# Weight preparation at the boundaries of the passes: who sums the last pair, when each part is rounded, and where the second weights' fetches stand in the queue

**Trace summary.** The page is one execution under the profiler, slowest core; times in us unless marked ns, Lnnn a source line. Parts: engine busy times, 40 slices in busy tenths (PEclk is TensorE's granted clock), DMA queues, the critical chain, the costliest instruction groups (busy, mean ns, idle before and its releaser), DMA issues.

```text
span 1697.3 us, 27992 instructions
## 1 busy us (share of the span) xinstructions
PE 1671.7 (98%) x11361; PEld 1502.7 (89%) x11361; DVE 1044.9 (62%) x1569; ACT 725.2 (43%) x1182; POOL 348.9 (21%) x443
## 2 busy tenths in 40 slices
PE   7899999999999999999999999999999999999999
PEld 7788988898899999999999899999998899999998
DVE  8866656755747555555557655555557766666664
ACT  4555555555535433333334433333435433333332
POOL 6745533643106300000006200000006200000000
PEclk9899999999999999999999999999999999999999
DMA  8233333443213322222224211111112222222221
GB/s 218 79 113 108 108 113 100 118 116 102 70 47 106 123 77 76 75 81 76 79 77 136 85 54 52 50 53 51 56 62 84 103 78 75 79 77 76 79 70 56
DMA packets 129024, 145.86 MB, mean 86 GB/s; under 512 B 47488, under 2 KB 73088, under 8 KB 128896
## 3 DMA queue, kind: packets, MB, share of 16 engines
q1 hardware_dynamic: 79152, 127.95, 23.0%
q10 hardware_dynamic: 49744, 16.13, 3.8%
HBM read 96.86 MB, written 47.19 MB: 85 GB/s over the span
## 4 chain that ended last, share of the span: by engine, by line
PE 91%; DVE 6%; DMA 1%; ACT 1%; issue 1%; SPq 0%; POOL 0%; ACTq 0%; DVEq 0%
PE zw L620 8%; PE zw L622 8%; PE zw L621 8%; PE acc L705 6%; PE xy L620 6%; PE xy L622 6%; PE xy L621 6%; PE acc L707 5%; PE acc L706 5%; PE acc L711 4%; PE acc L712 4%; PE acc L713 4%; PE att L711 4%; PE att L712 4%; PE att L713 4%; PE att L705 2%
## 5 line engine op out<-in xcount | busy, mean ns | idle before, releaser
L1223 DVE TENSOR_TENSOR g_lo<-g_raw,g_hi 128x1024 fp32r<-128x1024 f32 x144 | 198.3, 1380 | 8.6 <-ACT g_raw L928 8.6
L916 ACT COPY x_sum<-xy 128x256 f32<-128x256 f32 x144 | 52.4, 365 | 297.3 <-PE xy L622 297.1
L1190 DVE TENSOR_TENSOR x_sum<-xy,x_sum 128x256 f32<-128x256 f32 x144 | 60.6, 421 | 187.4 <-ACT x_sum L916 187.4
L620 PE MATMUL xy<-xr_hi,w1r_hi 128*128 128x256 f32 x576 | 166.3, 289 | 6.9 <-DVE w1s_lo L1312 3.2
L524 POOL TENSOR_TENSOR w_sum<-w_raw 128x256 f32<-128x256 f32 x16 | 17.4, 1090 | 714.2 <-DMA w_raw<-in_moe_w_in_dram 713.6
L622 PE MATMUL xy<-xr_hi,w1r_lo 128*128 128x256 f32 x576 | 163.7, 284 | 0.0
L621 PE MATMUL xy<-xr_lo,w1r_hi 128*128 128x256 f32 x576 | 163.7, 284 | 0.0
L705 PE MATMUL acc<-g_hi,w_hi 128*128 128x512 f32 x400 | 163.2, 408 | 0.0
L706 PE MATMUL acc<-g_lo,w_hi 128*128 128x512 f32 x400 | 156.7, 392 | 0.0
L707 PE MATMUL acc<-g_hi,w_lo 128*128 128x512 f32 x400 | 156.6, 391 | 0.0
L1214 DVE TENSOR_TENSOR g_raw<-zw,x_sum 128x512 f32<-128x512 f32 x144 | 99.1, 688 | 92.1 <-PE zw L622 92.1
(11 more groups left out here) (212 smaller groups left out, 4846.5 us busy)
## 6 DMA issues: line engine op xcount, KB each, us to landing
partial<-y_stage SPq DMA_DIRECT2D x72, 256.0 KB, 2.1
y_part<-partial SPq DMA_DIRECT2D x18, 1024.0 KB, 5.8
x_raw<-first_layer_t SPq DMA_DIRECT2D x18, 1024.0 KB, 7.7
x_raw<-attended_t SPq DMA_DIRECT2D x10, 1024.0 KB, 8.2
first_layer_t<-y_stage SPq DMA_DIRECT2D x36, 256.0 KB, 2.0
out_dram<-y_stage SPq DMA_DIRECT2D x36, 256.0 KB, 2.0
w_raw<-in_moe_w_in_dram SPq DMA_DIRECT2D x16, 512.0 KB, 4.1
kv_stage<-in_v_dram SPq DMA_DIRECT2D x56, 144.0 KB
```

The source lines that it names most:

```text
L620: nc.tensor.matmul(dst, s_hi[i], m_hi[i], start=first and i == 0, stop=False, skip_group_check=True)
L1223: nc.vector.tensor_tensor(g_lo[:, p], g_raw[:, p % 2], g_hi[:, p].bitcast(fp32), ALU.subtract)\
```

**Timings so far.**

- median of three runs: 1695.6 us
- profiled execution, its own time: 1699.08 us
- its span: 1697.3 us
- mean granted clock of TensorE: 0.995
- PE busy: 1671.7 us (98%)
- DVE (VectorE) busy: 1044.9 us (62%)
- ACT (ScalarE) busy: 725.2 us (43%)
- POOL (GpSimd) busy: 348.9 us (21%)
- chain that ended last: PE 91%, DVE 6%, DMA 1%, ACT 1%

**Computes.**

```python
def _attn_ref(q, k, v):              # B, H, S, D = 8, 8, 576, 64
    k_p = k.reshape(B, H, 72, 8, D).mean(axis=3)
    v_p = v.reshape(B, H, 72, 8, D).mean(axis=3)
    attn = softmax(q @ k_p.T / sqrt(D))
    return attn @ v_p
x = attn_out.transpose(0, 2, 1, 3).reshape(4608, 512)
# layer 1: w_in 512 x 2048, w_out 2048 x 512
h = x @ w_in;  x = (h * sigmoid(h)) @ w_out
# layer 2, weights of its own
h = x @ w_in2; out = (h * clip(h + 3, 0, 6) / 6) @ w_out2
```

**Patch.** In passes 1 to 3, the sums of pair 3 of the first weights move from GpSimd to VectorE (place U+14 of the last step). ScalarE rounds pairs 0 and 1 at places 6 and 7 (before: 4 and 5), pair 2 at U+16 (U+12), and pair 3 in two parts at U+28 and U+30 (U+16); VectorE's remainders of pair 2 stay at U+18, those of pair 3 go to U+30 and END (U+21). The fetches of second weights 0 to 3 move behind the stores of y (two behind the second store, two behind the fourth), those of 4 to 7 behind the fetches of the partial sums and of x. Second weights are rounded at places 1, 1, 2, 6, 7, U, U+2, U+4 (before: 1 to 8). The arithmetic is the same. Left out of the diff: the new semaphore's declaration and the first pass's calls, which keep their order.

```diff
--- before.py
+++ after.py
@@ -125,8 +125,11 @@
 
 
 
-W1_ROUND_AT = [4, 5, U + 12, U + 16]
-W1_SPLIT_AT = [U + 18, U + 21]
+W1_ROUND_AT = {6: [(0, 0), (0, 1)], 7: [(1, 0), (1, 1)], U + 16: [(2, 0), (2, 1)], U + 28: [(3, 0)], U + 30: [(3, 1)]}
+W1_SUM_AT = U + 14
+W1_SPLIT_AT = {U + 18: [(2, 0), (2, 1)], U + 30: [(3, 0)], END: [(3, 1)]}
+
+W2_AT = [1, 1, 2, 6, 7, U, U + 2, U + 4]
 
 
 def w1_splits(ps, p):
...
@@ -483,9 +487,6 @@
 
             for s in range(STEPS):
                 ps, blk = divmod(s, NB)
-                if ps and blk == 0:
-                    for f in range(4, NF):
-                        load_w2(ps, f)
                 if ps % 2:
                     load_part(s)
                 if s < FREE:
@@ -499,10 +500,14 @@
                 if blk == NB - 1 and ps + 1 < PASSES:
                     load_w1(ps + 1, 2)
                     load_w1(ps + 1, 3)
-                    for f in range(4):
-                        load_w2(ps + 1, f)
+                if ps and blk == 0:
+                    for f in range(4, NF):
+                        load_w2(ps, f)
                 for j in range(NK):
                     store_y(s, j)
+                    if blk == NB - 1 and ps + 1 < PASSES and j % 2:
+                        load_w2(ps + 1, j - 1)
+                        load_w2(ps + 1, j)
                 if blk == NB - 2 and ps + 1 < PASSES:
                     load_w1(ps + 1, 0)
                     load_w1(ps + 1, 1)
@@ -513,7 +518,7 @@
         def _(pool):
             def sums(ps, p):
 
-                n = 4 * (ps * NPAIR + p)
+                n = 4 * (ps * NPAIR + p if ps == 0 else NPAIR + 3 * (ps - 1) + p)
                 raw, sums_ = w1_source(ps, p)
                 a11, a21, a12, a22 = w1_blocks(raw)
                 s3, s2, s4 = (sums_[:, i].rearrange("p (c f) -> p c f", c=2) for i in range(3))
@@ -604,7 +609,6 @@
                 split_w1(ps, 0)
                 split_w1(ps, 1)
                 sums(ps, 2)
-                sums(ps, 3)
                 if ps == 2:
                     nc.gpsimd.memset(three[:], 3.0).then_inc(three_ready, 1)
                 for f in range(NF):
@@ -986,13 +990,20 @@
                 act.wait_ge(x_summed, 4)
                 nc.scalar.activation(xs_hi[:, 2], x_sum[:, 0], ACT.Copy).then_inc(first_x_rounded, 1)
 
-            def round_w1(ps, p):
+            def round_w1(ps, p, part):
                 raw, sums_ = w1_source(ps, p)
-                act.wait_ge(w1_summed, 4 * (ps * NPAIR + p) + 4)
+                if ps == 0:
+                    act.wait_ge(w1_summed, 4 * (p + 1))
+                elif p < 3:
+                    act.wait_ge(w1_summed, 4 * (NPAIR + 3 * (ps - 1) + p + 1))
+                else:
+                    act.wait_ge(w1_last_summed, 4 * ps)
                 if ps:
                     act.wait_ge(zw_done, NPAIR * (ps * NB - 1) + p + 1)
-                nc.scalar.activation(w1r_hi[:, p], raw, ACT.Copy).then_inc(w1_rounded, 1)
-                nc.scalar.activation(w1s_hi[:, p], sums_, ACT.Copy).then_inc(w1_rounded, 1)
+                if part == 0:
+                    nc.scalar.activation(w1r_hi[:, p], raw, ACT.Copy).then_inc(w1_rounded, 1)
+                else:
+                    nc.scalar.activation(w1s_hi[:, p], sums_, ACT.Copy).then_inc(w1_rounded, 1)
 
             def round_w2(ps, f):
                 src, landed = w2_source(ps, f)
...
@@ -1166,13 +1180,16 @@
                                 round_g(s, p - 1)
                             relu_rest(s, p)
                     if s == 0 and place == 1:
-                        round_w1(0, 3)
+                        round_w1(0, 3, 0)
+                        round_w1(0, 3, 1)
                     if s == 0 and place in W2_FIRST_AT:
                         round_w2(0, W2_FIRST_AT.index(place))
-                    if ps and blk == 0 and 1 <= place <= NF:
-                        round_w2(ps, place - 1)
+                    for f in range(NF):
+                        if ps and blk == 0 and place == W2_AT[f]:
+                            round_w2(ps, f)
                     if blk == NB - 1 and ps + 1 < PASSES and place in W1_ROUND_AT:
-                        round_w1(ps + 1, W1_ROUND_AT.index(place))
+                        for p, part in W1_ROUND_AT[place]:
+                            round_w1(ps + 1, p, part)
                     for j in range(NK):
                         if ps % 2 == 0 and place == evac_at(s, j):
                             evacuate(s, j)
@@ -1303,13 +1320,28 @@
                 nc.vector.tensor_tensor(xs_lo[:, 2], x_sum[:, 0], xs_hi[:, 2].bitcast(fp32), ALU.subtract)\
                     .then_inc(x_split, 1)
 
-            def split_w1(ps, p):
+            def sum_w1(ps, p):
+
+                n = 4 * (ps - 1)
                 raw, sums_ = w1_source(ps, p)
-                n = 2 * (ps * NPAIR + p)
-                dve.wait_ge(w1_rounded, n + 1)
-                nc.vector.tensor_tensor(w1r_lo[:, p], raw, w1r_hi[:, p].bitcast(fp32), ALU.subtract).then_inc(w1_split, 1)
-                dve.wait_ge(w1_rounded, n + 2)
-                nc.vector.tensor_tensor(w1s_lo[:, p], sums_, w1s_hi[:, p].bitcast(fp32), ALU.subtract).then_inc(w1_split, 1)
+                a11, a21, a12, a22 = w1_blocks(raw)
+                s3, s2, s4 = (sums_[:, i].rearrange("p (c f) -> p c f", c=2) for i in range(3))
+                dve.wait_ge(w1_loaded[p % 2], 16 * (2 * (ps - 1) + p // 2 + 1))
+                nc.vector.tensor_tensor(s3, a11, a21, ALU.subtract).then_inc(w1_last_summed, 1)
+                dve.wait_ge(w1_last_summed, n + 1)
+                nc.vector.tensor_tensor(a21, a21, a22, ALU.add).then_inc(w1_last_summed, 1)
+                dve.wait_ge(w1_last_summed, n + 2)
+                nc.vector.tensor_tensor(s2, a21, a11, ALU.subtract).then_inc(w1_last_summed, 1)
+                dve.wait_ge(w1_last_summed, n + 3)
+                nc.vector.tensor_tensor(s4, a12, s2, ALU.subtract).then_inc(w1_last_summed, 1)
+
+            def split_w1(ps, p, part):
+                raw, sums_ = w1_source(ps, p)
+                dve.wait_ge(w1_rounded, 2 * (ps * NPAIR + p) + part + 1)
+                if part == 0:
+                    nc.vector.tensor_tensor(w1r_lo[:, p], raw, w1r_hi[:, p].bitcast(fp32), ALU.subtract).then_inc(w1_split, 1)
+                else:
+                    nc.vector.tensor_tensor(w1s_lo[:, p], sums_, w1s_hi[:, p].bitcast(fp32), ALU.subtract).then_inc(w1_split, 1)
 
             def evacuate(s, j):
 
...
@@ -1404,9 +1437,13 @@
                     if s == 0 and place == 0:
                         shift(FIRST, first_s_banks[FIRST], (first_s_read, first_s_read))
                     if s == 0 and place in (1, 3):
-                        split_w1(0, 2 if place == 1 else 3)
+                        for part in range(2):
+                            split_w1(0, 2 if place == 1 else 3, part)
+                    if blk == NB - 1 and ps + 1 < PASSES and place == W1_SUM_AT:
+                        sum_w1(ps + 1, NPAIR - 1)
                     if blk == NB - 1 and ps + 1 < PASSES and place in W1_SPLIT_AT:
-                        split_w1(ps + 1, 2 + W1_SPLIT_AT.index(place))
+                        for p, part in W1_SPLIT_AT[place]:
+                            split_w1(ps + 1, p, part)
                     for j in range(NK):
                         if ps % 2 and place == evac_at(s, j):
                             evacuate(s, j)
```

More of the change, by code:

```diff
@@ L338, in build @@
         uh_done = sem("uh_done")
+        w1_last_summed = sem("w1_last_summed")
         g_split = sem("g_split")
@@ L1126, in attend_first @@
                 copy_p(1)
-                round_w1(0, 0)
+                round_w1(0, 0, 0)
+                round_w1(0, 0, 1)
                 exp(3)
                 copy_x(0)
-                round_w1(0, 1)
+                round_w1(0, 1, 0)
+                round_w1(0, 1, 1)
                 copy_p(2)
@@ L1143, in attend_first @@
                                ab[0][:SP].rearrange("r (a h) -> r a h", a=2)[:, :, :2 * D]).then_inc(k_next_copied, 1)
-                round_w1(0, 2)
+                round_w1(0, 2, 0)
+                round_w1(0, 2, 1)
             attend_first()
@@ L1369, in attend_first @@
                 norm(3)
-                split_w1(0, 0)
-                split_w1(0, 1)
+                for p in range(2):
+                    for part in range(2):
+                        split_w1(0, p, part)
                 first_block()
```

**Predicted.** TensorE bounds the kernel; the change can win its idle time near three pass boundaries and the clock lost with it. Terms -3.7 -0.3 -1.7 -1.2 +0.6 = -6.3 us take 1695.6 to 1689.3 us, range 1686.0 to 1694.0.

**After the run.** Change in run time: -0.22%.

In the timing that compares the two kernels on one chip the kernel before took 1696.6 us and the changed one 1693.5 us, each the median of 16 runs: a ratio of 0.9978, interval 0.9971 to 0.9985. By the ratio that is 3.7 us faster (2.5 to 4.9), where 6.3 us were forecast; the two medians lie 3.2 us apart.

The account below looks back on a forecast made before the run.

Parts of the forecast that it names:

- Stores before fetches, 3.7 us at the last boundary: At the last boundary, fetches put behind the stores remove TensorE's 2.0 us idle and about 1.7 us of clock loss.
- 0.3 us of the same wait at the boundary near 930 us: At the boundary before the last, fetches behind the stores also remove 0.3 us of TensorE's wait for u2.
- Early rounding makes the 1.7 us wait in the last step before the fourth pass: One step before the last boundary, rounding the first pairs behind places 4 and 5 removes TensorE's 1.7 us wait.
- Second weights from place 6 on, 1.2 us: Rounding most second weights from place 6 on removes most of two 0.8 us waits for c22: 1.2 us won.
- VectorE is ahead of need in the unit phase, so the added work costs 0.2 us a boundary: Four sums added on VectorE, 1.7 us a boundary, mostly fit its lead; cost 0.2 us a boundary, 0.6 us in all.
- The feared way to a slower kernel, late second weights: Later fetches arrive late, ScalarE stands at place 1 or 2, copies slip some 4 us: about 1702 us; slower 0.07.

**Why the prediction was right in direction and 2.6 us too large.**

The main cause of the gain is in two parts of the change: the stores of the results no longer stand in the queue behind fetches that wait for VectorE, and most second weights are rounded later. With these two alone the kernel before took 1691.2 and 1691.1 us, 4.2 and 5.1 us less by the ratios (2.5 to 5.8, 3.6 to 6.6), which is all that the change gained (3.7 us). In the traces the largest piece is the order of the queue at the start of the fourth pass: ScalarE's wait for a staging buffer fell from 6.28 to 0.62 us, TensorE's 2.0 us wait and the 1.7 us of lowered clock behind it went, and the fourth pass became 5.0 us shorter (386.0 to 381.0 us); a wait of 0.8 us in it went with the new places of the second weights. How the gain divides between the two is not shown by the times: with the order alone the comparison gives 0.9 us (-0.7 to 2.4).

The main cause of what was missing: at the start of the third pass (near 930 us) a new wait of 2.0 us came up, and the clock lost 1.7 us behind it. Rounding the first two pairs of first weights two places later puts GpSimd's remainders of them beside VectorE's sums of x, which took 2.33, 2.77 and 2.23 us in place of 1.22, 1.11 and 1.11 us. At this boundary it is VectorE that evicts the results, so its delay reaches the first addition of the new pass. With these two pairs rounded early there, and everything else as changed, the kernel took 1688.5 us against 1693.0 us for the change in the same comparison, and TensorE had no wait left.

Point by point:

- **Stores before fetches, 3.7 us at the last boundary: the mechanism was right in the trace.** With only the queue's order changed, the fourth pass went from 386.0 to 382.7 us, 3.3 us. One reading was off: of the four fetches the third waits for the last remainder (1311.62 us), not the first, which was issued at 1309.65 us. And waiting in the queue was only part of it: the store also took 4.57 us to land, against a median of 2.1 us.
- **0.3 us of the same wait at the boundary near 930 us: wrong.** That wait lay 16 us into the third pass and stayed at 0.3 us with the queue's order alone; it went when the second weights' places were changed too.
- **Early rounding makes the 1.7 us wait in the last step before the fourth pass: right.** It is absent from the changed kernel, and came back as 1.8 us when the rounding was put back early.
- **Second weights from place 6 on, 1.2 us: right, a little small.** With this and the queue's order alone both waits of 0.8 us went, and those of 0.3 us; the time fell from 1694.6 us with the order alone to 1691.2 us (medians of two comparisons).
- **VectorE is ahead of need in the unit phase, so the added work costs 0.2 us a boundary: this step failed.** The prediction counted the four moved sums (1.7 us) and the last remainder. It missed that the later rounding lengthens work that is already there, by 3.9 us in the three sums of x. Nor had VectorE much in hand near 930 us: in the kernel before its first addition of the pass ended 0.6 us before the matmul that needs it (935.26 and 935.86 us). Its first eviction, which followed the start of the step by 40.0 us before, followed it by 43.3 us (from 888.12 to 928.15 us, and from 887.05 to 930.32 us): roughly 3.9 us and the moved 1.7 us, less 2.2 us for the remainders of pair 3, which now come behind the first evictions. The term was 0.6 us for three boundaries and should have been some 3.7 us at this one: 2.0 of waiting and 1.7 of clock. The moved sums were not the cause: with GpSimd doing them again the wait near 930 us was 1.9 us and the time 1693.2 us.
- **The feared way to a slower kernel, late second weights, did not come about.** ScalarE waited 1.0 us for them at the fourth pass's start, and no wait of TensorE came of it.

The sum with measured terms: -5.0 in the fourth pass and +0.7 in the third is -4.3 us, and the comparison gives -3.7 (2.5 to 4.9). In the third pass 2.8 us of waits went (1.7, 0.8 and 0.3) and 3.7 us came. That the time fell within the stated range, 1686.0 to 1694.0 us, owes something to its width: the forecast of 1689.3 us was that of a kernel without the new wait, and that kernel, with the two pairs rounded early near 930 us, took 1688.5 and 1688.6 us.

The late rounding was thus worth nothing on balance: the kernel before with only the queue's order and the second weights' places took 1691.2 and 1691.1 us, not slower than the whole change at 1693.0 to 1693.5 us. Alone it is a disaster: the kernel before with only the two pairs rounded later took 1716.3 us, since GpSimd's sums of the last pair then end at 939.47 us, after the pass has begun, with both ScalarE and VectorE in line behind them. The later places of the last pair and the new order of the queue are what make late rounding bearable, and not who sums that pair: with both of them and GpSimd still summing, the time was 1693.2 us.

One thing stays open. The lengths of passes 3 and 4 fall more from trace to trace than the times do, by up to 2.7 us: with the queue's order alone they give -3.0 us, and the comparison gives -0.9 us (-2.4 to +0.7). The kernel before was traced once, in an execution of 1699.08 us, 2.5 us above its median. If the clock does not fall behind its 2.0 us wait in every execution, its trace is a dear one; but the start of the program varies as much. This was only argued; it wasn't tried.

**What to carry to other kernels.**

In a queue that runs in order, put what releases a buffer soon (stores) ahead of what waits for a late producer. When an instruction of GpSimd is moved, look at which VectorE instructions it then lies beside, and price these and not only the moved one; the same collision was free near 550 us, where ScalarE evicts, and cost 3.7 us near 930 us, where VectorE does. And where stages differ in who does what, a schedule by stage can beat one schedule for all: by 4.5 us here, for two numbers.

**What the runs showed of the hardware.**

- VectorE's sums of x (128x512, both inputs in SBUF) ended 0.55 us after the GpSimd instruction beside them ended, three times in a row, at 2.2 to 2.8 us each. Beside GpSimd's shorter sums they took 1.11 to 1.22 us, and 0.69 us where GpSimd was done (at 1299.62 us, in the changed kernel with early rounding). Pair 3's remainders, 1.22 and 0.95 us in the changed kernel, took 2.27 and 2.01 us where they met GpSimd's.
- A wait of TensorE of 1.8 us was followed by a lowered clock in some traces and not in others, at the same place of the program. With the queue's order and second weights changed, the stretch of 50 us around it had 0.97 in both traces; in the kernel before, 1.00:

```profile
1250.00:1300.00 50.00, 48.17 (x284) 43.21 (x283) 31.37 (x39) 21.78 (x30) 25.19 (x20) 0.97 0.25 85
```

```profile
1250.00:1300.00 50.00, 48.30 (x293) 43.28 (x292) 31.40 (x40) 20.87 (x29) 22.82 (x17) 1.00 0.25 85
```

  The upper is the one with 0.97 (1.8 us of waiting, 1.5 us of clock), the lower the kernel before (1.7 us). With the queue's order alone, and in the changed kernel with early rounding, the same 1.8 us had 1.00. All four waits of 1.9 to 2.0 us at the starts of passes were followed by a lowered clock (1.7 us), one of 2.2 us was not (1.00 from 1300 to 1350 us). So the price of a short wait can be nearly twice its length, and by one trace it can't be told whether it will be.
